# Scan prologue and r loads moved, U copied in two groups of eight heads

## What was changed

Nine fills of zeros move from GpSimd to ScalarE, which copies a column of zeros over them, with a semaphore `act_set` of their own. Before the loop's reads of T come to the usual place, the first read of T is issued one iteration's step earlier, ahead of the stores of the second L. Two of the checks of w are made one iteration later, and so are their loads and all checks that follow; VectorE waits for the first solve before it prepares chunk 2. The load of r for chunk i + 1 is issued behind that of V in iteration i (before: r of chunk i behind the copy of its U). U signals after eight of sixteen head pairs and after the rest, is copied in two parts, and the state product runs in two parts.

```diff
@@ sync
             sp.wait_ge(pool_set, NSET_POOL)
             go()
+            sp.wait_ge(act_set, NSET_ACT)
+            go()
             for i in range(-3, NC):
...
+                if i == -1:
+                    get_t(0)
...
                 if valid(i + 2):
                     put_l(i + 2)
-                if valid(i + 1):
+                if i >= 0 and valid(i + 1):
                     get_t(i + 1)
...
-                if i > -3 and 2 * (i + 3) + 1 < NCHK:
-                    load_check(2 * (i + 3))
-                    load_check(2 * (i + 3) + 1)
+                if i > -2 and 2 * (i + 2) + 1 < NCHK:
+                    load_check(2 * (i + 2))
+                    load_check(2 * (i + 2) + 1)
@@ gpsimd
+            pool.memset(zero_col[:, :], 0.0).then_inc(zero_set, 1)
...
-            for t in (g_t[:, :], uv_s[:, :, :, :], t_m[:, :, :, :], z_d[:, :, :, :], m_s[:, :, :, :], z_f[0][:, :, :, :],
-                      z_f[1][:, :, :, :], w_s[:, :], g_n[0][:, :, :, :]):
-                pool.memset(t, 0.0).then_inc(pool_set, 1)
@@ scalar
-            def copy_u(n):
-                act.wait_ge(pe_u, n + 1)
-                wait_pos(act, pe_ds, n)
-                wait_pos(act, pe_ut, 2 * n)
+            def copy_u(n, part):
+                if part == 0:
+                    act.wait_ge(pe_u_first, n + 1)
+                    wait_pos(act, pe_ds, n)
+                    wait_pos(act, pe_ut, 2 * n)
+                else:
+                    act.wait_ge(pe_u, n + 1)
+                hs = slice(HH // 2 * part, HH // 2 * (part + 1))
                 for half in range(2):
                     rows = slice(64 * half, 64 * half + 64)
-                    last = act.activation(uv_s[rows, half, :, 0:D], wide(p_w, rows), ACT.Copy, scale=-1.0)
+                    last = act.activation(uv_s[rows, half, hs, 0:D], wide(p_w, rows)[:, hs, :], ACT.Copy, scale=-1.0)
                 last.then_inc(u_copied, 1)
...
+            act.wait_ge(zero_set, 1)
+            for t in (g_t[:, :], uv_s[:, :, :, :].rearrange("p r h x -> p (r h x)"),
...
+                rows, cols = t.shape
+                act.activation(t, zero_col[0:rows, :].broadcast_to([rows, cols]), ACT.Copy).then_inc(act_set, 1)
+            act.wait_ge(act_set, NSET_ACT)
             act.wait_ge(pool_set, NSET_POOL)
             for i in range(-2, NC):
                 if valid(i):
-                    copy_u(i)
-                    load_r(i)
+                    copy_u(i, 0)
+                    copy_u(i, 1)
...
                 if valid(i + 1):
                     load_v(i + 1)
+                    load_r(i + 1)
@@ vector
+                if i == -1:
+                    dve.wait_ge(solve_step, SOLVE)
+                    dve.sem_inc(chunk_seen, 1)
                 if valid(i + 3):
                     decay_after(i + 3)
...
-                if 2 * (i + 3) + 1 < NCHK:
-                    check(2 * (i + 3))
-                    check(2 * (i + 3) + 1)
-                if i == 5:
+                if i == -3 or i > -2 and 2 * (i + 2) + 1 < NCHK:
+                    check(2 * max(i + 2, 0))
+                    check(2 * max(i + 2, 0) + 1)
+                if i == 6:
@@ tensor
-                for hh, half in each():
-                    last = mm(p_w[own(half), at64(hh)], z_f[n % 2][own(half), hh, :, :].rearrange("p g t -> p (g t)"),
-                              w_s[own(half), D * hh:D * hh + C])
-                last.then_inc(pe_u, 1)
+                for part, done in enumerate((pe_u_first, pe_u)):
+                    for hh, half in each(HH // 2 * part, HH // 2 * (part + 1)):
+                        last = mm(p_w[own(half), at64(hh)], z_f[n % 2][own(half), hh, :, :].rearrange("p g t -> p (g t)"),
+                                  w_s[own(half), D * hh:D * hh + C])
+                    last.then_inc(done, 1)
...
             def make_ds(n):
-                pe.wait_ge(u_copied, n + 1)
-                go()
-                for hh, half in each():
-                    last = mm(p_w[lanes(half), at64(hh)], bk_s[n % 3][:, half, hh, :],
-                              uv_s[:, half, hh, :])
+                for part in range(2):
+                    pe.wait_ge(u_copied, 2 * n + part + 1)
+                    go()
+                    for hh, half in each(HH // 2 * part, HH // 2 * (part + 1)):
+                        last = mm(p_w[lanes(half), at64(hh)], bk_s[n % 3][:, half, hh, :],
+                                  uv_s[:, half, hh, :])
                 last.then_inc(pe_ds, 1)
```

More of the change, by code:

```diff
@@ L189, in build_program @@
     w_any = cc("w_any", [P, 1], F32)
+    zero_col = cc("zero_col", [P, 1], F32)
     chh = Carve(h_off, h_end)
@@ L268, in build_program @@
         pool_set = sem("pool_set")
+        zero_set = sem("zero_set")
+        act_set = sem("act_set")
         q_ready = sem("q_ready")
@@ L284, in build_program @@
         u_copied = sem("u_copied")
+        pe_u_first = sem("pe_u_first")
         ut_copied = sem("ut_copied")
@@ L368, in build_program @@
         SOLVE = 2 * (BLK - 1) + 2
-        NSET_DVE, NSET_RAW, NSET_EYE, NSET_POOL = 4, 2, 9, 18
+        NSET_DVE, NSET_RAW, NSET_EYE, NSET_POOL, NSET_ACT = 4, 2, 9, 9, 9
         def schedule(tail, prep):
@@ L923, in front_hi @@
                 high_part(bass.ds(BT * blk, BT), xn_hi)
+            act.wait_ge(zero_set, 1)
+            for t in (g_t[:, :], uv_s[:, :, :, :].rearrange("p r h x -> p (r h x)"),
+                      t_m[:, :, :, :].rearrange("p h g s -> p (h g s)"), z_d[:, :, :, :].rearrange("p h g s -> p (h g s)"),
+                      m_s[:, :, :, :].rearrange("p h g s -> p (h g s)"),
+                      z_f[0][:, :, :, :].rearrange("p h g s -> p (h g s)"),
+                      z_f[1][:, :, :, :].rearrange("p h g s -> p (h g s)"), w_s[:, :],
+                      g_n[0][:, :, :, :].rearrange("p r j d -> p (r j d)")):
+                rows, cols = t.shape
+                act.activation(t, zero_col[0:rows, :].broadcast_to([rows, cols]), ACT.Copy).then_inc(act_set, 1)
+            act.wait_ge(act_set, NSET_ACT)
             act.wait_ge(pool_set, NSET_POOL)
@@ L1210, in _ @@
                     dve.wait_ge(pool_set, NSET_POOL)
+                    dve.wait_ge(act_set, NSET_ACT)
                 if valid(i + 2):
@@ L1740, in _ @@
             go()
+            pe.wait_ge(act_set, NSET_ACT)
+            go()
             for i in range(-2, NC):
@@ L1750, in _ @@
                     sum_squares(0, acc_bank[0], 0)
-                    pe.wait_ge(u_copied, NC)
+                    pe.wait_ge(u_copied, 2 * NC)
                     go()
```

## The computation

```python
for t in range(S):
    y[:, :, t] = np.einsum('bhd,bhde->bhe', rt, state)
    Sa = np.einsum('bhde,bhe->bhd', state, at)
    state_decay = state * wt[:, :, None, :] - np.einsum('bhd,bhe->bhde', Sa, bt)
    state = state_decay + np.einsum('bhd,bhe->bhde', vt, kt)
x = x / rms * rms_g
x = (silu(x @ w_gate) * (x @ w_val)) @ w_out
...
out += P[:, e:e + 1] * (np.maximum(x @ w1[e], 0.0) @ w2[e])
```

## The kernel as it stood

| | |
|---|---|
| measured, median of 3 | 2314.11 us |
| profiled execution, time | 2304.08 us |
| profiled execution, span | 2302.4 us |
| granted TensorE clock, mean | 0.986 |
| PE busy | 2180.1 us, 95% of the span |
| PEld busy (weight loads) | 1975.1 us, 86% |
| DVE busy | 746.8 us, 32% |
| ACT busy | 446.7 us, 19% |
| POOL busy | 522.5 us, 23% |

### One profiled run, no edit

How to read it: one execution, slowest core, us unless ns; L and a number is a source line. 1 busy time by engine, 2 the same in 40 slices (tenths; PEclk the granted TensorE clock), 3 DMA queues, 4 the chain that set the end, 5 groups by cost and what they waited for, 6 DMA issues and landing times.

```text
span 2302.4 us, 52551 instructions
## 1 busy us (share of the span) xinstructions
PE 2180.1 (95%) x22030; PEld 1975.1 (86%) x22030; DVE 746.8 (32%) x1172; ACT 446.7 (19%) x705; POOL 522.5 (23%) x695
## 2 busy tenths in 40 slices
PE   2788888889999999999999999999999999999999
PEld 1778888878888888999999999999999999999998
DVE  7456555232222221622222222222222222222222
ACT  0121212222222222111111111111111111111111
POOL 5456454244222225220300200300200300200000
PEclk9998999999999999999999999999999999999999
DMA  3555555331000001010100100100100100100000
GB/s 85 105 110 106 109 99 102 68 80 30 15 9 5 23 0 51 15 36 0 50 0 4 48 0 0 51 0 5 46 0 0 50 0 5 36 0 0 15 23 30
DMA packets 216079, 81.09 MB, mean 35 GB/s; under 512 B 180736, under 2 KB 200192, under 8 KB 215936
## 3 DMA queue, kind: packets, MB, share of 16 engines
q1 hardware_dynamic: 160016, 71.10, 12.9%
q10 hardware_dynamic: 55920, 7.87, 2.2%
HBM read 66.34 MB, written 12.58 MB: 34 GB/s over the span
## 4 chain that ended last, share of the span: by engine, by line
PE 91%; DMA 3%; issue 2%; POOL 1%; DVE 1%; SPq 1%; ACTq 0%; ACT 0%; DVEq 0%; POOLq 0%
PE pair L1823 42%; PE pair L1835 35%; PE pair L1510 13%; DMA r_t<-in_r_T_dram 2%; PE pair L1659 1%; DMA uv_s<-in_v_dram 0%; PE pair L1580 0%; PE pair L1628 0%; SPq L446 0%; ACTq L905 0%; POOL tt L737 0%; POOL tt_tmp L732 0%; PE pair L1812 0%; DVE mask L1200 0%; DMA stage<-in_moe_w_val_dram 0%
## 5 line engine op out<-in xcount | busy, mean ns | idle before, releaser
L1835 PE MATMUL pair<-e_dn,h_hi 128*128 128x320 f32 x3072 | 680.1, 308 | 0.0
L1823 PE MATMUL pair<-x_hi,e_up 128*128 (+1 forms) x1920 | 625.3, 391 | 0.0
L1378 DVE SCALAR_TENSOR_TENSOR h_lo<-pair,h_hi 128x512 fp32r<-128x512 f32 x384 | 265.5, 691 | 958.7 <-ACT h_hi L999 958.4
L1835 PEld LDWEIGHTS pair<-e_dn,h_hi 128*128 128x128 f32 x3072 | 529.1, 188 | 30.0 <-issue 0.5
L1835 PE MATMUL pair<-e_dn,h_lo 128*128 128x320 f32 x1536 | 474.6, 309 | 0.0
L1823 PE MATMUL pair<-x_lo,e_up 128*128 (+1 forms) x1152 | 453.6, 394 | 0.0
L999 ACT ACTIVATE h_hi<-pair 128x512 fp32r<-128x512 f32 x384 | 230.0, 599 | 1146.3 <-PE pair L1823 1146.3
L1823 PEld LDWEIGHTS pair<-x_hi,e_up 128*128 128x128 f32 x1920 | 360.6, 188 | 66.0
L1835 PEld LDWEIGHTS pair<-e_dn,h_lo 128*128 128x128 f32 x1536 | 288.3, 188 | 0.0
L1823 PEld LDWEIGHTS pair<-x_lo,e_up 128*128 128x128 f32 x1152 | 216.2, 188 | 33.5
L696 POOL CAST e_up<-stage 128x512 fp32r<-128x512 f32 x48 | 29.4, 613 | 837.0 <-PE pair L1835 811.4
(11 more groups left out here) (165 smaller groups left out, 2002.7 us busy)
## 6 DMA issues: line engine op xcount, KB each, us to landing
stage<-in_moe_w_dram SPq DMA_DIRECT2D x96, 128.0 KB, 2.7
stage<-in_moe_w_dram SPq DMA_DIRECT2D x64, 160.0 KB, 3.0
w_ext<-in_w_T_dram SPq DMA_DIRECT2D x48, 80.0 KB
x_raw<-in_b_T_dram SPq DMA_DIRECT2D x24, 160.0 KB
x_raw<-in_k_T_dram SPq DMA_DIRECT2D x24, 160.0 KB
a_raw<-in_a_T_dram SPq DMA_DIRECT2D x24, 160.0 KB
w_chk<-in_w_dram SPq DMA_DIRECT2D x16, 240.0 KB, 4.0
uv_s<-in_v_dram ACTq DMA_DIRECT2D x24, 160.0 KB, 3.8
```

The lines of the kernel that those rows point to most:

```text
L1378: dve.scalar_tensor_tensor(out=h_lo[:, fc % 2, :], in0=h_bank[fc % 4][:, :], scalar=0.0, in1=h_hi[:, fc % 2, :].bitcast(F32), op0=ALU.max, ...
L1823: last = pe.matmul(bank[:, :], weights[:, wt, cols], x[:, xt, at], start=(i == 0), stop=(i == len(parts) - 1))
L1835: last = pe.matmul(acc_bank[j][:, 0:DM], h[:, fc % 2, cols], weights[:, part, fc, :], start=(fc == 0 and i == 0), stop=(fc == chunks - 1 a ...
```

## On the chip

Faster: a run takes 1.0% less time than it did.

The changed kernel takes 2288.72 us against 2312.35 us, a ratio of 0.9897 (95% interval 0.9868 to 0.9926): 23.6 us less. The two profiled executions differ by 17.4 us (2302.4 and 2285.0 us), and all of it lies in the scan. That start is therefore a second measure of every run, in one execution each. It is not exact: slow executions, over 1.5% above the fastest of their kernel, are left out of the ratios (one of four of the changed kernel, at 2315.01 us, and two of five of the kernel with r alone moved), and the other three of the changed kernel still lie between 2279.05 and 2290.79 us.

A forecast was written before the change was run, and what follows sets the result against it. TensorE was taken to set the pace in the scan, with the MLP stage's length unchanged. The terms 10 + 6 + 3 + 4 + 4 = 27 us came off 2314 us, giving 2287 us, between 2268 and 2307.

The forecast's parts named there:

- 10 for r: In the scan: r leaves a chunk earlier, so its six waits go; 10 of their 16.5 us counted.
- 6 for U in groups: State product: its first half runs under the second copy of U; 6.4 us of waits and part of issue gaps, 6 us.
- 11 for the prologue: Before the first U: fills on ScalarE 3 us, VectorE waiting for the first solve 4 us, T ahead of L 4 us.
- the copy of U^T would end the wait in its place: At the waits for r in the scan: the copy ends the wait instead, so only 10 of 16.5 us count.
- VectorE's free start: Prologue: GpSimd's fills held VectorE; with them on ScalarE 3 us, since the load of w must land anyway.
- a first solve: Prologue: VectorE waits instead of preparing a later chunk, beside which a GpSimd subtraction took 2.17 us; 4 us counted.
- reads of T no longer behind the stores of L: Prologue: stores of L stood ahead of T's reads from 59.20 to 63.70 us; 4 us counted.
- the forecast had allowed for Z: First chunk: Z, read behind the stores of L, soon ends the wait, so T ahead of L counts 4 us.
- The slower end: Scan: chunk 2's preparation on the path, r loads delaying every solve 2 to 3 us; about 2340 us, chance 0.06.

## Afterwards

### Why the prediction was right, and which of its terms were not

**The main cause is the earlier load of r.** With that one edit in the kernel before, the time fell to 0.9904 of it (0.9858 to 0.9950), the whole gain of the change (0.9897). With everything else in and r at its old place, the ratio was 0.9984 (0.9963 to 1.0005). Before, r was asked for only after ScalarE had copied U, and where the chain of waits names it its transfer took 7.6 to 9.5 us, when TensorE had already run out of other work; with r loaded a chunk ahead, no wait is put down to it.

**The total was right by errors that cancelled, which is luck.** The forecast was 27 us off 2314 us (10 for r, 6 for U in groups, 11 for the prologue); 23.6 us were measured. With r alone the time fell by 19.4 us (2303.41 to 2283.97 us on one chip) and the scan by 21.3 us, while prologue and groups together, without r, gave a ratio of 0.9984, whose interval holds 1.

**r was counted too small.** The forecast took 10 of the 16.5 us that the table of waits put down to r, because the copy of U^T would end the wait in its place. Both halves of that step were off. The idle time ahead of and inside the products with r was 26.4 us, since 8.2 us more stood there without a label and the table ended before the last chunk's wait; and it fell to 5.0 us with r alone, so the copy of U^T held TensorE back little. Not all of that was kept. The waits for T grew, from none behind the first chunk to 9.8 us in four, and TensorE's idle and other time between the first U and the MLP fell by 15.6 us. The missing step of the forecast is the clock: TensorE's busy time for the same matmuls fell too, by 5.9 us (355.06 to 349.19 us), at a granted clock of 0.94 in place of 0.93. What r is worth also depends on what stands beside it: by the starts of the MLP 21.3 us alone, 23.8 us with the prologue, 10.2 us with prologue and groups, in one execution each; by the ratios 0.96%, 0.54% and 0.87%.

**The prologue did what was predicted, and the end did not see it.** The first product with T came 13.4 us earlier (11 us were counted): VectorE's free start gave 3.7 us (3 counted), a first solve of 12.6 in place of 17.9 us 5.3 us (4 counted), and reads of T no longer behind the stores of L some 4.5 us (4 counted). The step that failed is the sum: time won in the first chunk was added to the end as if all later work would follow at the old distance. Already in the first chunk TensorE stood 6.69 us for Z, whose reads come behind the stores of L, and then ran at half the clock, so the first U came only 4.4 us earlier; the forecast had allowed for Z, but with too little. With the prologue alone, U was 5.5 us early in the first chunk, 3.0 us in chunk 4, 0.2 us in chunk 7, and the kernel took 0.9988 of the time before (0.9970 to 1.0006), an interval that leaves no room for 11 us.

**The head start went in two ways.** With the prologue alone it went into slower matmuls: from the first U to the MLP TensorE's busy time rose from 355.06 to 364.42 us, at a granted clock of 0.89 in place of 0.93, while the rest of that stretch fell from 58.8 to 56.6 us. Why the clock was lower is open, and it is one execution of each. With the first reads of Z moved ahead of the stores of L as well, the first U gained another 4.5 us, and it went into waits: those for T of later chunks rose from 6.7 to 19.1 us, and the MLP began 6.5 us later than in the changed kernel.

**A likely reason for the waits for T stands in SyncE's issues.** In the changed kernel, 80 to 100 us (start us, us, what, times):

```profile
79.93 0.33 SPq L468 DMA_DIRECT2D t_scratch<-tt  x1
...
85.29 4.72 SPq L450 DMA_DIRECT2D l_scratch<-lm  x8
90.19 3.64 SPq L479 DMA_DIRECT2D t_m<-t_scratch  x6
```

T of chunk 1 was solved and its store issued at 79.93 us, but its reads are issued only at 90.19 us, behind eight stores of the L of the chunk after, which wait until VectorE has masked that L (to 85.14 us). The product with T began at 95.75 us, after a wait of 0.56 us. The change put T ahead of L for the first chunk alone; in every other chunk the reads of T come behind the stores of the L that TensorE made in the same iteration, so an earlier T is not read earlier. That this order makes the waits for T is argued from these issues and not shown by a run; T ahead of L in every chunk was not tried.

**For U in groups no gain can be measured.** 6 us were counted. The wait for the copy, 0.66 us ahead of the state product in chunk 1, became one of 0.55 us in its middle, and the stretch took 2.65 us before and 2.72 us after. With r early, TensorE's busy time for the same matmuls was 7 to 11 us longer with the groups than without (349.2 to 356.1 us, 347.6 to 358.2 us), at a granted clock of 0.92 in place of 0.94 and 0.95; with r late and the prologue in it was 4.0 us shorter (364.4 to 360.4 us). No interval of the times shows a loss or a gain, none of them is narrow enough to shut out 6 us, and why the clock differed is open.

**The slower end did not come about.** The forecast gave it 0.06: VectorE's wait for the first solve would push chunk 2 onto the path, and the r loads would delay every solve by 2 to 3 us. That wait cost VectorE 4.92 us, and no matmul stood for the chunk that it then prepared. The r loads beside the L, T and Z transfers show in the landing times: reads of L 2.1 us before and 2.8 us after (median), stores of Z 1.9 and 2.9 us, reads of T 2.0 us in both. That is 0.7 and 1.0 us for two of them.

### What to carry to other kernels

Time won at the start of a pipelined loop need not reach its end: before adding a prologue's gain to the total, look which wait would come next in a late iteration, and run the prologue alone. When a load is late, count all idle time ahead of its consumer, the unlabelled part as well, and compare the busy time of the same matmuls at the clocks granted before and after: between these kernels it differed by up to 17 us (347.6 to 364.4 us, one execution each), as much as the waits did. A queue that issues in order ties a ready transfer to the wait of the one ahead of it; and halving a copy to overlap it pays only if the second half isn't waited for just the same.

### What the runs showed of the hardware

GpSimd and VectorE held each other up much more than their busy times suggest. Before, a chain of small mask instructions of VectorE beside GpSimd's fills stood open from 5.82 to 12.69 us, where without them the copy took 0.19 us (first line below); and during the first solve two of GpSimd's small operations took 2.17 and 2.14 us, where their neighbours took about 0.3 us. VectorE's timeline of the kernel before, 0 to 25 and 37 to 56 us, has the copy, and the scans that began 0.2 us ahead of each slow operation:

```profile
5.82 6.87 DVE L1200 COPY mask<-both_masks 64x64 f32<-64x64 f32 x1 [2.34 <-POOL minus_half L687]
...
48.82 2.34 DVE L1055 TENSOR_TENSOR_SCAN q_ex<-w_ext,resets 104x1040 f32<-104x1040 f32 x1
...
51.74 2.32 DVE L1072 TENSOR_TENSOR_SCAN p_ex<-w_ext,resets 104x1040 f32<-104x1040 f32 x1
```

The slow operations of GpSimd began at 49.07 and 51.95 us, and each ended as its scan did (51.24 beside 51.16 us, 54.08 beside 54.06 us). In the changed kernel, with VectorE waiting, none of the solve's 30 steps took over 0.4 us. The Trainium skill (SBUF — State Buffer, "SBUF: two separate sides") says that VectorE and GpSimd share a pair of ports as an exclusive lock, and that an operation of VectorE with two inputs in SBUF and one of GpSimd that reads SBUF block each other, the second for the whole instruction of the first; this trace agrees for the two scans, which read two tensors each, by the numbers just given.

TensorE's granted clock fell to 0.50 after 6.69 us of standing, and 64 small matmuls took 3.68 us in place of some 2 us in the kernel before. The Trainium skill (TensorE: Matmul & The Clock Gate, "What's actually happening") says that the clock is gated by how busy TensorE has lately been, with 1.2 and 2.4 GHz as its levels; this trace agrees, with 0.50 behind the wait and 1.00 from 73.5 us on. One stretch does not fit the simple reading that a stand lowers the clock: behind the longer stand of 10.31 us the first products with T were granted 1.00, and yet 58 of them took 3.36 us, where 61 took 1.99 us in the next chunk; why is open.
